# Batch 2's attention: dividing the weights before the values' product, with features on partitions

## What was changed

For batch 2's units alone, VectorE sums the exponentials of a row, adds the small constant, takes the reciprocal and multiplies the weights in place, before they are turned. The values' product swaps its operands: the values (without the column of ones) are the stationary operand and the turned weights move, so the output has 64 features of a head on partitions and 64 tokens in columns. Two heads stand above one another in the two halves of the partitions, as in a turned x. ScalarE copies each unit's half of the PSUM bank to where the turned x went; the turn of x and its copy are gone for batch 2. Batch 1 is as before.

```diff
+            def divide(n):
+                g = n % G
+                dve.wait_ge(exp_done, n + 1)
+                dve.tensor_reduce(den[:, :], sc[:, g, :, :], AX_X, ALU.add).then_inc(psum_done, 1)
+                dve.wait_ge(psum_done, n - UPB + 1)
+                dve.tensor_scalar(den[:, :], den[:, :], 1e-9, None, ALU.add).then_inc(den_done, 1)
+                dve.wait_ge(den_done, n + 1)
+                dve.reciprocal(rden[:, :], den[:, :]).then_inc(rden_done, 1)
+                dve.wait_ge(rden_done, n + 1)
+                dve.tensor_tensor(sc[:, g, :, :], sc[:, g, :, :], rden[:, :].unsqueeze(2).to_broadcast([P, HG, SC]),
+                                  ALU.mult).then_inc(p_scaled, 1)
...
             def turn_weights(n):
-                pe.wait_ge(exp_done, n + 1)
+                if n < UPB:
+                    pe.wait_ge(exp_done, n + 1)
+                else:
+                    pe.wait_ge(p_scaled, n - UPB + 1)
...
             def values(n):
-                need(pe, norm_done, n)
+                need(pe, norm_done, min(n, UPB))
+                need(pe, x_out, n - UPB)
...
                 for h in range(HG):
                     for a in range(A):
                         qs = slice(a * HALF, (a + 1) * HALF)
-                        mm = pe.matmul(ps[qs, PV_B, h * VD:(h + 1) * VD], pT[:, g, h, qs],
-                                       vw[0:SC, A * (t % TPB) + a, HG * g + h, :], start=True, stop=True)
+                        left, right = pT[:, g, h, qs], vw[0:SC, A * (t % TPB) + a, HG * g + h, :]
+                        if n < UPB:
+                            mm = pe.matmul(ps[qs, PV_B, h * VD:(h + 1) * VD], left, right, start=True, stop=True)
+                        else:
+                            at = (PG * g + h // 2) * P + a * HALF
+                            mm = pe.matmul(ps[h % 2 * D:(h % 2 + 1) * D, PV_B, at:at + HALF], right[:, 0:D], left,
+                                           start=True, stop=True)
...
+            def copy_values(n):
+                t, g = n // G, n % G
+                act.wait_ge(pv_done, n + 1)
+                need(act, x_split, t)
+                act.activation(xraw[:, PG * g:PG * (g + 1), :],
+                               ps[:, PV_B, PG * g * P:PG * (g + 1) * P].rearrange("p (t n) -> p t n", n=P), ACT.Copy)\
+                   .then_inc(x_out, 1)
...
             # TensorE, batch 2
                 turn_weights(n)
                 if n > UPB:
                     values(n - 1)
-                if n % G == 1 and n // G > TPB:
-                    turn_x(n // G - 1)
...
             # VectorE, batch 2
+            divide(UPB)
             for n in range(UPB, UNITS):
...
                 if n % G == 0:
                     copy_weights(n)
-                if n > UPB:
-                    normalise(n - 1)
+                if n < UNITS - 1:
+                    divide(n + 1)
```

More of the change, by code:

```diff
@@ L119, in sparse_attention_moe @@
             TURN_ORDER += [("q", n // G + 1)]
-        if n % G == 1 and n // G > TPB:
-            TURN_ORDER += [("x", n // G - 1)]
-    TURN_ORDER += [("x", NT - 1)]
     TURN = {what: i for i, what in enumerate(TURN_ORDER)}
-    assert len(TURN) == len(TURN_ORDER) == 4 * TPB + 2 + 2 * TPB
+    assert len(TURN) == len(TURN_ORDER) == 5 * TPB + 2
     x2_rows = nc.dram_tensor("x2_rows", [N, DM], F32, kind="Internal").ap()
@@ L305, in sparse_attention_moe @@
         norm_done = sem("norm_done")
+        psum_done = sem("psum_done")
+        p_scaled = sem("p_scaled")
+        x_out = sem("x_out")
         x_high = sem("x_high")
@@ L641, in split_x @@
                 b, at = t // TPB, tokens(t)
-                pool.wait_ge(turn_emptied, TURN["x", t] + 1)
+                if b == 0:
+                    pool.wait_ge(turn_emptied, TURN["x", t] + 1)
+                else:
+                    pool.wait_ge(x_out, G * (t - TPB + 1))
                 pool.tensor_copy(xTh[b][:, :, at], xraw[:, :, :]).then_inc(x_high, 1)
@@ L995, in _ @@
             half_step(2 * s + 2)
-            turn_x(NT - 1)
             for h in range(2 * s + 3, 2 * SPB):
@@ L1226, in high_a @@
                 if t == 0:
-                    act.wait_ge(norm_done, UNITS)
+                    act.wait_ge(pv_done, UNITS)
                 if t == 1:
@@ L1303, in _ @@
                     copy_weights(n)
-                    if n // G > TPB:
-                        copy_x(n // G - 1)
+                if n > UPB:
+                    copy_values(n - 1)
             s = UNIT_STEP + UNITS - UPB
             tanh(s)
+            copy_values(UNITS - 1)
             high_wo(0, 1)
@@ L1310, in _ @@
             high_w(FT - 2)
-            copy_x(NT - 1)
             high_wo(2)
@@ L1644, in _ @@
             gated(s)
-            normalise(UNITS - 1)
             for i in range(1, 7):
```

## The computation

```python
# attention: batch 2, 8 heads, 768 tokens, 64 features per head
scores_all = np.concatenate([scores_l_m, scores_s], axis=-1)   # window of 16 each way, 24 block maxima
scores_all = scores_all - np.max(scores_all, axis=-1, keepdims=True)
a = np.exp(scores_all)
a = a / (np.sum(a, axis=-1, keepdims=True) + 1e-09)
x = np.matmul(a, v_all)                          # v_all: v and the block means of v
x = x.transpose(0, 2, 1, 3).reshape(B * S, H * D)            # 1536 tokens x 512
# first mixture
g = x @ w_gate
x2 = (g * (1.0 / (1.0 + np.exp(-g))) * (x @ w_val)) @ w_out
# then a second mixture: 8 experts, the best one of each token, from x2
```

## Where the time went without the edit

| what | value |
|---|---|
| median of 3 runs | 596.22 us (594.64 to 596.3) |
| the profiled execution | 597.54 us, span 595.7 us |
| PE (TensorE) busy | 574.6 us, 96% |
| DVE (VectorE) busy | 219.7 us, 37% |
| ACT (ScalarE) busy | 213.6 us, 36% |
| POOL (GpSimd) busy | 205.3 us, 34% |
| share of PE in the chain that ended last | 92% |
| granted TensorE clock | 0.988 of full speed |

### One profiled run, no edit

How to read it: one execution, slowest core, us unless ns; L and a number is a source line. 1 busy time by engine, 2 the same in 40 slices (tenths; PEclk the granted TensorE clock), 3 DMA queues, 4 the chain that set the end, 5 groups by cost and what they waited for, 6 DMA issues and landing times.

```text
span 595.7 us, 10156 instructions
## 1 busy us (share of the span) xinstructions
PE 574.6 (96%) x3722; PEld 503.2 (84%) x3723; DVE 219.7 (37%) x432; ACT 213.6 (36%) x399; POOL 205.3 (34%) x175
## 2 busy tenths in 40 slices
PE   6999999999999999999999999998999999999993
PEld 5578788989999888999999988887878888888882
DVE  3496434555447221125522323246590023600000
ACT  4476433445445110223222242230233334434341
POOL 4426251223566100112233133000275455553542
PEclk9999999999999999999999999997899999999998
DMA  9999932211532300021221035000663114211110
GB/s 213 180 210 234 199 92 54 56 37 36 177 113 65 90 35 35 19 72 35 72 71 36 2 142 176 19 35 19 225 218 106 53 35 158 72 35 53 37 54 19
DMA packets 86714, 53.44 MB, mean 90 GB/s; under 512 B 46479, under 2 KB 77199, under 8 KB 86672
## 3 DMA queue, kind: packets, MB, share of 16 engines
q1 hardware_dynamic: 84352, 45.52, 30.3%
q0 software_dynamic: 2320, 7.34, 3.7%
HBM read 46.56 MB, written 6.55 MB: 89 GB/s over the span
## 4 chain that ended last, share of the span: by engine, by line
PE 92%; DVE 3%; issue 1%; DMA 1%; SPq 1%; ACT 1%; POOL 0%; POOLq 0%; DVEq 0%; ACTq 0%
PE ps L860 12%; PE ps L862 11%; PE ps L861 11%; PE ps L1068 8%; PE ps L1070 8%; PE ps L1069 8%; PE ps L876 6%; PE ps L878 6%; PE ps L877 5%; PE ps L772 2%; PE ps L811 2%; PE ps L764 2%; PE ps L837 2%; PE ps L1091 2%; PE ps L904 2%; PE ps L787 2%
## 5 line engine op out<-in xcount | busy, mean ns | idle before, releaser
L860 PE MATMUL ps<-xTh,wh 128*128 128x384 f32 x384 | 132.9, 346 | 0.0
L862 PE MATMUL ps<-xTh,wl 128*128 128x384 f32 x384 | 128.8, 335 | 0.0
L861 PE MATMUL ps<-xTl,wh 128*128 128x384 f32 x384 | 128.5, 335 | 0.0
L651 POOL TENSOR_TENSOR wl<-wraw,wh 128x1024 fp32r<-128x1024 f32 x24 | 58.8, 2454 | 183.2 <-ACT wh L1206 183.2
L860 PEld LDWEIGHTS ps<-xTh,wh 128*128 128x128 f32 x384 | 72.1, 188 | 2.5 <-issue 2.0
L861 PEld LDWEIGHTS ps<-xTl,wh 128*128 128x128 f32 x384 | 72.2, 188 | 0.0
L862 PEld LDWEIGHTS ps<-xTh,wl 128*128 128x128 f32 x384 | 72.1, 188 | 0.0
L1219 ACT ACTIVATE th<-ps 128x384 f32<-128x384 f32 x48 | 23.6, 492 | 114.5 <-PE ps L862 114.5
L876 PE MATMUL ps<-woh,ah 128*128 128x512 f32 x144 | 57.2, 397 | 0.6 <-DVE acts L1499 0.6
L1490 DVE SCALAR_TENSOR_TENSOR u<-th,ps 128x384 f32<-128x384 f32 x48 | 26.6, 553 | 80.8 <-ACT th L1219 80.8
L878 PE MATMUL ps<-woh,al 128*128 128x512 f32 x144 | 56.2, 390 | 0.0
(11 more groups left out here) (194 smaller groups left out, 905.4 us busy)
## 6 DMA issues: line engine op xcount, KB each, us to landing
staged<-in_moe_w SPq DMA_DIRECT2D x24, 512.0 KB, 4.1
wraw<-in_moe_w_gate SPq DMA_DIRECT2D x24, 256.0 KB, 3.1
wraw<-in_moe_w_val SPq DMA_DIRECT2D x24, 256.0 KB, 3.4
vw<-in_v SPq DMA_DIRECT2D x20, 192.0 KB, 5.3
kraw<-in_k SPq DMA_DIRECT2D x12, 256.0 KB, 4.9
qraw<-in_q SPq DMA_DIRECT2D x12, 256.0 KB, 5.7
vraw<-in_v SPq DMA_DIRECT2D x6, 512.0 KB, 7.0
woraw<-in_moe_w_out SPq DMA_DIRECT2D x12, 256.0 KB, 4.5
```

The costliest lines, as they stand in the source:

```text
L651: pool.tensor_tensor(wl[:, r, :, :], wraw[:, r, :, :], wh[:, r, :, :].bitcast(F32), ALU.subtract)\
L860: pe.matmul(o, wh[:, n % 2, part, col], xTh[b][:, t, tok], start=(t == 0), stop=False)
L861: pe.matmul(o, wh[:, n % 2, part, col], xTl[b][:, t, tok], start=False, stop=False)
L862: mm = pe.matmul(o, wl[:, n % 2, part, col], xTh[b][:, t, tok], start=False, stop=(t == KT - 1))
```

## Measured

Slower: a run takes 1.1% more time than it did.

The changed kernel takes 603.36 us (median of 4 runs, 602.0 to 604.54) against 596.26 us. The ratio is 1.0107, with a 95% interval of 1.0076 to 1.0137: slower by about 6.4 us by the ratio (the two medians are 7.1 us apart). Forecast were 594.3 us, between 592.9 and 596.3.

What follows compares the result with a forecast made beforehand. The prediction took TensorE's queue to bound batch 2's attention stage: 596.2 us less 2.5 for the turns of x plus 0.6 for the values' product gave 594.3 us, between 592.9 and 596.3.

Steps and rivals of the forecast that it cites:

- TensorE sets the pace: Batch 2's attention units between the first mixture's half steps: TensorE's matmuls never wait for another engine; only its queue counts.
- two smaller ones per tile: ScalarE's copies out of PSUM in batch 2 become two smaller ones per tile; no time was put on them.
- the other engines' slack: VectorE, ScalarE and GpSimd wait for TensorE in this stage; VectorE idled 1.98 us until the next tanh.
- six turns of x: TensorE, batch 2: four transposes for each of six tiles go, 0.42 us per tile, 2.5 us saved.
- the slower values' product: TensorE: neighbouring matmuls write the same half of the output partitions; 0.05 us more per unit, 0.6 us in twelve.
- the strongest way to the other side: Values' product loses all overlap: 0.28 us in each of twelve units, 3.4 us against 2.5, 597.1 us; slower 0.07.
- The division: VectorE, batch 2: divides 480 weights per partition instead of 256 features, about 1 us more, no wait expected.
- the rival explanation of the loss: Follow-ups' theory B: VectorE's long division product delays gate, mask and exponentials; 601 us or more with the split moved or two buffers.

## Looking back

### Why the prediction was wrong

**The main cause.** A new wait of ScalarE on GpSimd made the kernel slower. The change made ScalarE copy each attention unit's product as it comes, two copies per tile, into the one buffer that a turned x used to be copied into. A tile's first copy must wait until GpSimd has split the tile before into its high and low part. That split stands in GpSimd's queue behind the low part of the next weights, which waits for the high part, which ScalarE makes just before that copy. So after a high part ScalarE stood 4.4 us, four times (and 2.5 us a fifth time), for a chain that it had itself only just let start: 2.4 us of low part, 1.0 and 1.3 us of split. The tanh of the next step was queued behind that copy. In the chain of waits of the changed kernel this is to be read line by line (start us, us, what):

```profile
107.57 0.96 ACT wh L1225
108.60 2.39 POOL wl L654
110.98 0.99 POOL xTh L646
112.05 1.29 POOL xTl L648
113.70 0.49 ACT th L1238
```

TensorE is not in it, here or anywhere between two such tanhs. From one such tanh to the next, two steps later, the changed kernel took 14.65 us (113.70 to 128.35), where the kernel before took 13.20 us (110.53 to 123.73) at TensorE's own pace. Five waits of 20.2 us in all became 6.1 us of idle TensorE. With the split put ahead of the low part in GpSimd's queue, and nothing else, the kernel took 596.51 us, 0.9987 of the time before, against 603.36 us and 1.0107; with a second buffer for the copies and the order unchanged, 596.11 us and 0.999. Both put the stage in which batch 2's units run (from the tanh in the third unit's step to the last tanh of batch 1's mixture) at 89.25 us against 97.37 us.

**The step that failed.** The prediction said that TensorE sets the pace in this stage and that only what leaves or joins its queue counts; of ScalarE it said only that its copies become two smaller ones per tile, and put them at nothing. They cost five waits of 20.2 us and, with them, 8.1 us of the stage (97.37 - 89.25). The prediction took the other engines' slack as given. The slack belonged to an order: before, the copy of x came once per tile, right after the high part of weights, two steps after the copy before it. In those 13 us GpSimd had done the low part and the split, one after the other. The change brought in a copy one step later and kept the buffer, the wait and GpSimd's order. The diff shows the wait (the copy needs the split of the tile before); what it doesn't show is where the split stands in GpSimd's program, and the prediction did not follow it there.

**The sum for TensorE was right.** The forecast was 2.5 us saved by six turns of x less 0.6 us for the slower values' product, 1.9 us. With the wait out of the way, by either edit, the stage is 91.12 - 89.25 = 1.87 us shorter. (One of the twelve values' products lies ahead of it; counted from the tanh in the first unit's step, 85.30 us before and 85.47 us with the second buffer, the gain is 1.81 us.) Of the whole time that shows as 0.9987 (0.9966 to 1.0009) and 0.999 (0.997 to 1.001) of the time before, 0.6 to 0.8 us by the ratio; 1.87 us would be 0.9969, at the edge of both intervals. The traces show nothing given back later: from the end of the stage to the end of the span the profiled executions took 407.3 us before, 406.0 us with the split moved and 406.5 us with the second buffer. But in the changed kernel that stretch took 405.6 us, so one execution differs from another there by about as much as the gain; that is also why its span grew by 4.5 us only when its stage grew by 6.25. How much of the 1.87 us the whole time keeps stays open.

**The values' product.** As the strongest way to the other side the prediction named a values' product whose two halves of the output's partitions no longer overlap: 0.91 us per unit, an estimate from unsplit matmuls of 128 columns, 112 ns apart. It did not happen. The starts of TensorE's records in the changed kernel:

```profile
107.09 0.73 PE L824 MATMUL ps<-pT,vw 120*64 120x64 f32 x16
107.75 0.44 PE L873 MATMUL ps<-xTh,wh 128*128 128x384 f32 x1
```

The 16 records hold the engine for 0.66 us, against 0.62 us before: 0.04 us more per unit, 0.05 were forecast.

**VectorE.** The division was forecast to cost VectorE about 1 us more and to make nobody wait. Alone the multiplication of the weights took 0.66 us; beside GpSimd's low part of weights it took 2.79 us. That was the rival explanation of the loss. It falls with the second buffer, which left the division as it was and gave the whole time back. Within the loop of waits the multiplication did count: cut to 16 weights per partition it left the stage 2.36 us longer than before instead of 6.25 us. It counted only because the copy's wait had put the loop on the path: with the split moved as well, the same cut changed the stage by 0.01 us (89.26 against 89.25).

**The clock.** Near the end of the stage the granted clock of the profiled execution fell as well. TensorE was idle for 1.9 us of the 8 us from 150 to 158 us, at full clock; then the half steps' matmuls, 0.17 us apart until then, went 0.32 us apart, about half the rate (1.2 in place of 2.4 GHz). In PE's busy time by stretches of the changed kernel (us, busy, clock, DMA share, GB/s):

```profile
150.00:158.00 8.00, 6.13 (x54) 1.00 0.25 63
158.00:164.00 6.00, 6.00 (x38) 0.72 0.78 266
```

At 0.72 for 6 us that is 1.7 us, an estimate. With the split moved, and with the second buffer, TensorE was never idle in this stage and the clock is 1.00 in every stretch of it. That the idle time brought the fall about is likely but not shown: 1.7 us of idle time from 122 to 130 us, and again from 140 to 150 us, left the clock of the changed kernel at 1.00, and so did 4.1 us in all in the stage when the division multiplied only 16 weights per partition. 6.1 us idle and 1.7 us of clock less the 1.87 us saved make 5.9 us, near the 6.25 us by which the stage grew.

### What to carry to other kernels

When a change hands a buffer over in more or earlier pieces, follow the buffer's release, not only its filling: who frees it, and what stands ahead of that instruction in its engine's queue. An engine with 10 us of idle time can still be late if its next instruction in order waits for something else, above all for the engine that will wait for it. If TensorE sets the pace only because everybody's order fits, a copy put in front of a tanh is on the path as soon as it has to wait.

### What the runs showed of the hardware

VectorE's product of two operands in SBUF, here the weights and the reciprocals of their sums, and GpSimd's subtraction of two such operands do not run side by side. In the changed kernel the product began at 108.71, 0.11 us after GpSimd's low part, and ended at 111.50, 0.51 us after it: 2.79 us, where it takes 0.66 us alone. With 16 elements per partition in place of 480 it was the same wait (timeline of the kernel whose division multiplies 16 weights per partition, lines of the other instructions left out):

```profile
137.01 2.38 POOL L654 TENSOR_TENSOR wl<-wraw,wh 128x1024 fp32r<-128x1024 f32 x1 [9.46 <-ACT wh L1225]
137.12 2.30 DVE L1516 TENSOR_TENSOR sc<-sc,rden 128x16 f32<-128x16 f32 x1
139.34 0.60 POOL L646 CAST xTh<-xraw 128x512 fp32r<-128x512 f32 x1
...
146.49 0.17 DVE L1516 TENSOR_TENSOR sc<-sc,rden 128x16 f32<-128x16 f32 x1
```

2.30 us beside GpSimd and 0.17 us alone: it is a wait for the other instruction's end, not a slower rate. GpSimd pays in turn: its cast behind the full product took 1.05 us, behind the small one 0.60 us. The Trainium skill says this on the page "SBUF — State Buffer", section "Who interferes with whom": a VectorE instruction with two inputs in SBUF contends with a GpSimd instruction that reads SBUF, and the port pair that they share is an exclusive lock. The trace agrees, with the 2.30 us for 16 elements.
